# Turning an expert's rows two tiles in advance on VectorE, and making the table of busy experts first

### What does this kernel compute?

```python
def _moe2_ref(x, w_skip, w_gate, w1, w2) -> np.ndarray:
    N, D = x.shape                      # 4608, 512
    E = w_gate.shape[1]                 # 8
    skip_score = x @ w_skip
    do_compute = skip_score > 0
    out = x.copy()
    ...
    xc = x[do_compute]
    logits = xc @ w_gate
    e_idx = np.argmax(logits, axis=1)
    ...
    for e in range(E):
        mask = e_idx == e
        ...
        h = np.maximum(xc[mask] @ w1[e], 0.0)       # w1[e]: 512 x 1024
        y[mask] = gate_w[mask, None] * (h @ w2[e])  # w2[e]: 1024 x 512
    out[do_compute] = xc + y
    return out.astype(np.float32)
```

### What does the change do?

ScalarE does the hidden rows of tile 3 before it issues the load of the rows of tile 5. The six steps that make `tab_x` and `tab_n` (busy experts, number of tiles) move out of `list_turns` into `list_experts`, directly behind `list_counts`; the queue that loads weights waits only for these, and GpSimd's load of the rows of tile 4 waits for `list_rows` only. VectorE turns the rows of tile 5 before it splits the second expert's weights, and in the loop turns the rows of tile t + 2 behind `hidden_low(t)` and before the second half of the split, where it used to turn those of tile t + 1 between the first half of the split and the relu.

```diff
 act_program:
             act.wait_ge(m_tab, N_TAB)
+            hidden_high(3)
             load_xr(N_EARLY + 1)
-            hidden_high(3)
 dve_program:
+            def list_experts():
+                def chain(ins):
+                    chained(m_tab, ins)
+
+                chain(dve.tensor_tensor(m8[:, :, :], by_column(tile_no[:, 0:E], E), by_row(turn[:, :], E),
+                                        ALU.is_equal))
+                chain(dve.tensor_tensor(m8[:, :, :], m8[:, :, :], by_row(tile_no[:, 0:E], E), ALU.mult))
+                chain(dve.tensor_reduce(t8[:, :], m8[:, :, :], AX, ALU.add))
+                chain(dve.tensor_copy(tab_x[:, :], t8[:, :]))
+                chain(dve.tensor_copy(tab_n[:, 0:2], nb[:, 0:2]))
+                chain(dve.tensor_scalar(tab_n[:, 2:3], nb[:, 1:2], 1.0 - N_EARLY, None, ALU.add))
+                assert steps[m_tab] == N_EXPERTS
+
...
-                chain(dve.tensor_tensor(m8[:, :, :], by_column(tile_no[:, 0:E], E), by_row(turn[:, :], E),
-                                        ALU.is_equal))
-                chain(dve.tensor_tensor(m8[:, :, :], m8[:, :, :], by_row(tile_no[:, 0:E], E), ALU.mult))
-                chain(dve.tensor_reduce(t8[:, :], m8[:, :, :], AX, ALU.add))
-                chain(dve.tensor_copy(tab_x[:, :], t8[:, :]))
-                chain(dve.tensor_copy(tab_n[:, 0:2], nb[:, 0:2]))
-                chain(dve.tensor_scalar(tab_n[:, 2:3], nb[:, 1:2], 1.0 - N_EARLY, None, ALU.add))
                 assert steps[m_tab] == N_TAB
...
             list_counts()
+            list_experts()
             relu(2)
             list_rows()
...
             hidden_low(3)
+            turn_rows(N_EARLY + 1)
             with dve.If(dve.value_load(tab_n[0:1, 0:1], min_val=1, max_val=E) > 1):
                 for part in range(2):
                     split_low(1, part)
...
                             split_next(t, 0)
-                            turn_rows(t + 1)
                             relu(t)
                             rows_low(t + 1)
                             finish(t - 1)
                             hidden_low(t)
+                            turn_rows(t + 2)
                             split_next(t, 1)
 pool_program:
-            pool.wait_ge(m_tab, N_TAB)
+            pool.wait_ge(m_tab, N_ROWS)
             load_xr(N_EARLY)
 sp_program:
-            sp.wait_ge(m_tab, N_TAB)
+            sp.wait_ge(m_tab, N_EXPERTS)
             n_busy = sp.value_load(tab_n[0:1, 0:1], min_val=1, max_val=E)
 counts:
-        N_ROWS = N_COUNTS + 8
-        N_TAB = N_ROWS + 9
+        N_EXPERTS = N_COUNTS + 6
+        N_ROWS = N_EXPERTS + 8
+        N_TAB = N_ROWS + 3
```

### What does the profiler show before the change?

One profiled execution on the slowest core, in us unless ns is written; L12 is line 12 of the kernel. 1 busy time (PEld: TensorE's weight loads), 2 busy tenths in 40 slices (PEclk: granted clock), 3 DMA queues, 4 the chain that ended last, 5 costly groups with the idle time before them and its releaser, 6 DMA issues.

```text
span 1264.5 us, 19886 instructions
## 1 busy us (share of the span) xinstructions
PE 1232.7 (97%) x6468; PEld 1008.1 (80%) x6469; DVE 714.2 (56%) x1588; ACT 441.5 (35%) x712; POOL 87.1 (7%) x113
## 2 busy tenths in 40 slices
PE   7999999999999999999999999999999999999996
PEld 6678878877887887788788788888998778778785
DVE  6564386367448637745753764574437644564644
ACT  4553343333343423334333333113323322343322
POOL 1000000100100010010010001001010111111111
PEclk9999999999999999999999999999999989999999
DMA  5628312421521341243152213413463642553621
GB/s 171 230 102 270 129 58 73 129 85 54 167 90 56 107 161 51 67 156 100 51 151 105 67 51 103 115 56 107 155 202 89 227 141 82 177 160 98 198 66 38
DMA packets 82648, 148.52 MB, mean 117 GB/s; under 512 B 21487, under 2 KB 40431, under 8 KB 82448
## 3 DMA queue, kind: packets, MB, share of 16 engines
q1 hardware_dynamic: 63840, 124.58, 30.7%
q0 software_dynamic: 6640, 17.49, 4.1%
q10 hardware_dynamic: 12096, 5.51, 1.8%
HBM read 117.75 MB, written 34.13 MB: 120 GB/s over the span
## 4 chain that ended last, share of the span: by engine, by line
PE 91%; DVE 3%; issue 2%; ACT 1%; DMA 1%; SPq 1%; ACTq 0%; DVEq 0%; POOL 0%; POOLq 0%
PE ps_v L453 8%; PE ps_g L453 7%; PE ps_v L455 7%; PE ps_v L454 7%; PE ps_o L475 7%; PE ps_o L474 7%; PE ps_o L476 7%; PE ps_g L455 7%; PE ps_g L454 7%; PE ps_o L642 3%; PE ps_o L644 3%; PE ps_o L643 3%; PE ps_g L620 2%; PE ps_g L622 2%; PE ps_g L621 2%
## 5 line engine op out<-in xcount | busy, mean ns | idle before, releaser
L1026 DVE TENSOR_TENSOR hraw<-ps_g,hraw 128x512 f32<-128x512 f32 (+1 forms) x108 | 71.4, 662 | 188.4 <-ACT hraw L758 187.7
L453 PE MATMUL ps_g<-weights_sb 128*128 128x512 f32 (+1 forms) x432 | 167.8, 388 | 2.1 <-DVE hraw L1026 1.6
L453 PE MATMUL ps_v<-weights_sb 128*128 128x512 f32 (+1 forms) x432 | 166.7, 386 | 2.7 <-DVE hraw L1032 1.9
L766 ACT ACTIVATE h_hi<-hraw 128x512 fp32r<-128x512 f32 (+1 forms) x108 | 65.7, 608 | 290.9 <-DVE hraw L1032 273.4
L455 PE MATMUL ps_g<-weights_sb 128*128 128x512 f32 (+1 forms) x432 | 163.8, 379 | 0.0
L454 PE MATMUL ps_g<-weights_sb 128*128 128x512 f32 (+1 forms) x432 | 163.7, 379 | 0.0
L455 PE MATMUL ps_v<-weights_sb 128*128 128x512 f32 (+1 forms) x432 | 163.3, 378 | 0.0
L454 PE MATMUL ps_v<-weights_sb 128*128 128x512 f32 (+1 forms) x432 | 163.2, 378 | 0.0
L474 PE MATMUL ps_o<-weights_sb,h_hi 128*128 128x512 f32 x408 | 160.3, 393 | 0.0
L1049 DVE SCALAR_TENSOR_TENSOR product<-y,wrb 128x512 f32<-128x512 f32 x252 | 159.6, 683 | 0.0
L475 PE MATMUL ps_o<-weights_sb,h_hi 128*128 128x512 f32 x408 | 158.9, 390 | 0.0
(11 more groups left out here) (250 smaller groups left out, 1916.8 us busy)
## 6 DMA issues: line engine op xcount, KB each, us to landing
weights_sb<-wo_split SPq DMA_DIRECT2D x96, 512.0 KB, 3.6
wrb<-in_w SPq DMA_DIRECT2D x24, 512.0 KB, 6.5
xt_in<-in_x_cols SPq DMA_DIRECT2D x16, 512.0 KB, 4.3
xa<-in_x_rows SPq DMA_DIRECT2D x16, 512.0 KB, 4.5
out<-y SPq DMA_DIRECT2D x8, 1024.0 KB, 6.1
wo_split<-weights_sb SPq DMA_DIRECT2D x12, 512.0 KB, 3.3
xres<-sorted_rows POOLq DMA_DIRECT2D x21, 257.0 KB, 3.0
xr<-sorted_rows ACTq DMA_DIRECT2D x84, 64.0 KB
```

The lines of the kernel that those rows point to most:

```text
L453: pe.matmul(ps[:, 0:w], whi, xhi, start=(k == 0), stop=False)
L766: act.activation(h_part(h_s[0], t, f), hraw[:, 0:w], ACT.Copy).then_inc(h_hi_done, 1)
L1026: dve.tensor_tensor(hraw[:, 0:w], ps_g[:, 0:w], hraw[:, 0:w], ALU.mult).then_inc(gmul, 1)
```

### What were the times without the change?

| | before |
|---|---|
| median of 3 runs | 1266.83 us (1263.77 to 1267.38) |
| profiled execution, own time | 1266.05 us |
| its span in the trace | 1264.5 us |
| PE busy | 1232.7 us (97%) |
| DVE busy | 714.2 us (56%) |
| ACT busy | 441.5 us (35%) |
| chain that ended last | PE 91%, DVE 3%, issue 2%, ACT 1%, DMA 1% |
| mean granted TensorE clock | 0.992 of full |

### What happened to the run time?

Change in run time: -0.27%.

| | before | after |
|---|---|---|
| median of 10 runs each | 1265.76 us (1263.77 to 1268.08) | 1261.90 us (1260.78 to 1265.14) |
| ratio, 95% interval | | 0.9973 [0.9962, 0.9984] |
| span of the profiled execution | 1264.5 us | 1259.3 us |
| PE busy | 1232.7 us | 1229.5 us |

A second measurement of the changed kernel, on another occasion and beside new runs of the kernel before, gave 0.9978 [0.9966, 0.9990]. So it is faster by 0.2 to 0.3%, about 3 us. 1.6 us of the 5.2 us between the two spans lie ahead of all that was changed: TensorE's transposes of the hidden rows of tile 0 start at 955.16 us against 956.79 us.

A forecast was written before the change was run, and what follows sets the result against it. TensorE carries 91% of the chain, so only its idle time can be won. The terms -3.5 + 0.7 + 0.4 + 0.2 = -2.2 us gave 1264.6 us, range 1260.8 to 1268.6.

The forecast's parts named there:

- loop term: At the later changes of expert: minus 3.5 us from the turn leaving relu's queue, plus 0.7 us coming back.
- entry term: At the entry of the loop over tiles: splits start 1.5 us later, the 1.08 us turn behind them goes: plus 0.4 us.
- the part that comes back: In the loop: the turn waits for rows, the split's second half starts about 1 us later: plus 0.7 us where tight.
- the step that failed: Early list of experts: weights load sooner without gain, VectorE's rate sets the split's end; its 1.3 us cost about 0.2 us.
- strongest way to a slower kernel: Entry and changes of expert: weights in flight delay rows, TensorE loses 1 us more at seven places: 1271 us; slower 0.1.
- the load's issue moves later: At the entry: hidden_high goes ahead of load_xr, moving the 1.86 us issue from 998.1 to about 999 us.

### Why was the prediction right, and where its steps missed?

The forecast was no change beyond 0.3%, by a sum of -2.2 us, at 1264.6 us. Measured were 1261.90 us and a ratio of 0.9973, inside the range, a little more gain than the sum gave. The outcome has one main cause: VectorE's turn of the rows out of the queue ahead of the relu is a gain in the loop and at the end, and the early table is what makes it affordable at the entry. With the turn moved alone the kernel took 1.0003 of the time before, with the early table alone 1.0006, with the two together 0.9983 and 0.9958, with all three parts (ScalarE's order too) 0.9973 and 0.9978, and with the change less the table 1.0015. That the sum came so near is partly luck: its loop term was 1.0 to 1.3 us too large, its entry term 0.4 to 0.7 us too high, and 0.8 us at the end stood in no term.

**The changes of expert: direction right, size too large.** The prediction gave minus 3.5 us for the shorter queue ahead of the relu, and plus 0.7 us for the turn that now stands ahead of the second half of the split. From the transposes of tile 5's hidden rows to those of the last tile the kernel before took 218.15 us and the changed one 216.68 and 216.39 us: minus 1.5 to 1.8 us, not minus 2.8. From tile to tile, the places that became shorter by 0.2 us or more give 2.9 us (3.4 us in the second trace of the changed kernel). What was undersized is the part that comes back: 0.4 us (0.7 us) in the tile from 1086.96 us on, and the most at a later change of expert. There VectorE's timeline in the changed kernel shows:

```profile
1176.00 1.11 DVE L1293 STREAM_TRANSPOSE xcols<-xr 128x512 f32<-128x512 f32 x1 [2.20 <-DMA xr<-sorted_rows]
1177.84 1.23 DVE L1322 TENSOR_TENSOR weights_sb<-product,weights_sb 128x1024 f32 x1 [0.73 <-ACT weights_sb L863]
...
1182.99 0.68 DVE L1303 TENSOR_TENSOR x_lo<-xcols,x_hi 128x512 fp32r<-128x512 f32 x1
1183.59 0.75 DVE L1337 SCALAR_TENSOR_TENSOR xres<-ps_o,xres 128x512 f32<-128x512 f32 x1
```

VectorE waits 2.20 us for rows, the split follows late, x_lo of the next tile ends at 1183.67 us, and TensorE, whose transposes start at 1183.22 us, then stands 1.37 us ahead of the first products. That tile takes 13.45 us where it took 12.34 us before, and 13.39 to 13.46 us in each of the six traces with the turn moved: plus 1.1 us at this one place, against 0.7 us foretold for all of them.

**The entry of the loop: the mechanism right, one term left out.** Plus 0.4 us was predicted, since the turn ahead of the weights makes the splits start 1.5 us later and 1.08 us of turn behind them is gone. The splits did start 1.36 us later, counted from the transposes of tile 3's hidden rows (6.93 us against 5.57 us). But with the turn 0.65 us of idle time ahead of it went too, which stood in the row of the kernel before, and TensorE's wait for the relu became 0.3 us shorter (3.95 us against 4.28 us) and not longer. From these transposes to those of tile 5 the kernel took 31.60 us before and 31.62 us (second trace 31.27 us) after, as the tile behind the wait took 14.78 and 14.56 us where it had been 14.42 us; why it did stays open. The rows were foretold to land near 1003 us on the clock of the kernel before; in the changed kernel VectorE has them at 1001.61 us, on a trace that runs about 1.3 us ahead.

**The table: the step that failed.** The prediction priced the early list at plus 0.2 us and nothing won, for the loads of the second expert's weights start sooner but VectorE's rate sets the end of the split. The 0.2 us are there (the time from the transposes of tile 1's hidden rows to those of tile 3 is 0.3 us longer in every kernel with the early table), and with the turn behind the splits earlier weights are worth little: with the table alone the entry took 31.06 us instead of 31.60 us, and the kernel 1.0006 of the time before. But the early loads of weights also clear the way for the small loads of rows. Left late, with the turn moved, the rows of tile 5 took 6.6 us from issue to landing instead of 2.3 us, TensorE waited 9.2 us instead of 3.95 us for the first relu, and the entry took 36.53 us instead of 31.62 us. With the turn alone it took 35.53 us, 3.9 us more than before, which used up what the loop and the last wait gained. So the table is worth 4.9 us at the entry against 0.3 us of cost. The prediction had this delay as its strongest way to a slower kernel, and did not see that one part of the change removes it. (Its price for that, 1 us more at each of seven places, makes 1271.6 us with the 1264.6 us of the forecast, where it wrote 1271 us.) Of such delays the Trainium skill, DMA: Bandwidth & Descriptors, section Issuing engines are not separate DMA queues, says that loads started by different engines run on the same 16 DMA engines and interleave. The traces agree that the two share what carries them: with the weights issued by SyncE still in flight, the rows issued by ScalarE took 6.6 us instead of 2.3 us.

**ScalarE's order: neutral in the sum, rather a cost.** With the turn and the table alone, and so the load ahead of `hidden_high(3)`, the rows have landed when VectorE is ready, and the wait for the first relu is 3.06 and 3.14 us; with all parts it is 3.95 and 3.81 us. From the transposes of tile 3's hidden rows to those of tile 5 that kernel took 29.46 and 29.75 us, with all parts 31.62 and 31.27 us; most of what the wait leaves of this is TensorE's clock, whose mean over the 16 us around the wait was 0.89 against 0.79 of full. Among runs with a mean clock of 0.995 or more the two kernels' medians are 0.9 us apart (1259.75 and 1260.68 us). The prediction held that the load's issue moves later (998.1 to about 999 us), and it did: 997.70 us on a trace that runs 1.3 us ahead.

**The end of the kernel: left out of the sum.** The stretch behind the transposes of the last tile took 11.04 us before and 8.59 us after. 0.8 us of it is the last wait, 3.07 and 3.04 us in the two traces with the turn in its old place and 2.21 to 2.22 us in all six with it moved, so it belongs to the change. By the timeline, before and after:

```profile
1245.42 0.69 DVE L1297 TENSOR_TENSOR x_lo<-xcols,x_hi 128x512 fp32r<-128x512 f32 x1 [0.21 <-ACT x_hi L841]
...
1246.77 0.60 PE L631 MATMUL ps_o<-ident,xn 128*128 128x128 f32 x4
...
1250.87 0.49 PE L642 MATMUL ps_o<-weights_sb,h_hi 128*128 x1 [3.07 <-issue]
```

```profile
1241.15 0.68 DVE L1303 TENSOR_TENSOR x_lo<-xcols,x_hi 128x512 fp32r<-128x512 f32 x1
...
1247.27 0.49 PE L642 MATMUL ps_o<-weights_sb,h_hi 128*128 x1 [2.22 <-DVE h_lo L1315]
```

In the kernel before, VectorE's relu of that tile and the x_lo behind it were late, x_lo ending at 1246.11 us, 0.66 us ahead of TensorE's transposes; in the changed kernel x_lo ends 2.2 us ahead of them (they start at 1244.02 us). That TensorE's instruction stream, held by them, then reaches the last products late is inferred from this; the profile shows the wait of the kernel before only as issue. The remaining 1.6 us is TensorE's clock, from the windows of both kernels (us, busy time and count of PE, PEld, DVE, ACT, POOL, granted clock, DMA share, GB/s):

```profile
1252.00:1254.00 2.00, 2.00 (x6) 1.53 (x5) 0.00 (x0) 0.00 (x0) 0.58 (x1) 0.50 0.18 37
1252.00:1258.00 6.00, 6.00 (x22) 4.63 (x20) 0.00 (x0) 0.00 (x0) 0.58 (x1) 0.77 0.15 44
```

```profile
1248.00:1252.50 4.50, 4.50 (x21) 3.69 (x21) 0.00 (x0) 0.00 (x0) 0.59 (x1) 1.00 0.22 58
```

Before, the clock fell to its lower level (0.50 of full, 1.2 GHz) behind the last wait and came back ahead of the end; after, it stayed at 2.4 GHz. This part is not a property of the change alone: the second trace of the very same changed kernel had the lower clock there, as did the kernel without the early table, and their ends took 10.13 and 10.19 us, while the other four traces with the moved turn kept the full clock (8.57 to 8.59 us). Both traces with the last wait above 3 us had the lower clock. The mean granted clock of every run says more: it was 0.995 or more in 15 of 52 runs of the kernel before, and in 23 of 40 runs of the kernels with turn and table (with or without ScalarE's order). So the full clock came more often with the change. Where in the kernel it was kept these means do not say, nor why. The Trainium skill, TensorE: Matmul & The Clock Gate, section What's actually happening, says that the throttled state is the default and that activity releases it, and calls the point of transition run-variable. The traces agree: each drop here follows an idle stretch (2.2 us or more), and whether it comes differs between runs of one kernel.

Put together for the first pair of traces: plus 0.3 us for the table's steps, 0.0 at the entry, minus 1.5 in the loop, minus 0.8 for the last wait, in all minus 2.0 us (minus 2.6 us with the second trace of the changed kernel), and minus 1.6 us for the clock at the end of this pair. That the two make minus 3.6 us, beside minus 3.4 us by the ratio 0.9973, is in part chance, as the clock also stayed up in some runs of the kernel before. That the clock alone made the difference is refuted: with the turn moved alone the clock at the end was full as well, and that kernel measured 1.0003; and among runs with a mean clock of 0.995 or more the changed kernel's median is 1260.68 us against 1263.78 us beside it.

### What carries over to other kernels?

Before an instruction that waits for a load is moved ahead of work that did not, ask what else is on the DMA engines when that load is issued: here 4 MB of weights asked for 9 us sooner decided whether the move cost 4 us at the entry or nothing. Price the parts of a change together, too: one whose own worth is nil can be the condition of another. And work taken out from ahead of a handover gains only until the next queue that it was moved into is late itself.

### What did the runs show of the hardware?

- Four loads of 64 KB issued within 3 us behind eight of 512 KB needed 5.5 to 7.5 us to land, against 2.0 to 2.5 us when the large ones were issued 9.2 us sooner.
- The granted clock at the end of the kernel fell to 0.5 of full behind an idle time of 2.2 us in two of six traces, in one of two traces of the same kernel; then the last stretch took 10.1 to 10.2 us instead of 8.6 us. At the entry of the loop, behind waits of 3.1 to 9.2 us, it fell in every trace; its mean from 1010 to 1026 us was 0.89 behind the waits of 3.1 us, 0.79 behind those of 3.5 to 4.3 us and 0.68 behind those of 8.3 and 9.2 us.
